# GpSimd makes no low parts of weights: VectorE makes them all before the mixes for r

## The edit

GpSimd's subtractions of weights are gone, and with them the separate semaphore for wk 1 and 2. VectorE makes wk 0 before the last state, and wk 1 to 3 and wr 0 and 1 after it, ahead of the mixes for r; the four pieces of wv come behind these mixes and before the first square. A low part of xk moves one pair of chunks earlier. ScalarE makes wk 1 before it fades the last state, the rest of wk and wr between and around the last two evictions, and all of wv behind the first steps of the mixes for r instead of between the later relus. TensorE waits for the pieces of wk in order, and for all of wv at once.

```diff
@@ gpsimd
-            def low(w, raw, i, hi, lo):
-                pool.wait_ge(hi, i + 1)
-                cols = slice(i * PIECE, (i + 1) * PIECE)
-                nc.gpsimd.tensor_tensor(w[1][:, cols], raw[:, cols], f32(w[0][:, cols]), ALU.subtract).then_inc(lo, 1)
...
-            for i in (0, 3):
-                low(wk, wk_raw, i, wk_hi, wk_lo)
-            for i in range(2):
-                low(wr, wr_raw, i, wr_hi, wr_lo)
-            for i in range(4):
-                low(wv, wv_raw, i, wv_hi, wv_lo)
@@ scalar
             high(wk, wk_raw, 0, wk_here, wk_hi)
             fade(9)
             mix_high(0, 3, 0)
+            high(wk, wk_raw, 1, wk_here, wk_hi)
             fade(10)
+            for i in range(2, 4):
+                high(wk, wk_raw, i, wk_here, wk_hi)
             evacuate_x(4)
-            for i in range(1, 3):
-                high(wk, wk_raw, i, wk_here, wk_hi)
-            evacuate_x(5)
-            high(wk, wk_raw, 3, wk_here, wk_hi)
             for i in range(2):
                 high(wr, wr_raw, i, wr_here, wr_hi)
+            evacuate_x(5)
             for k in range(KT):
                 mix_part(0, k, 1)
+            for i in range(4):
+                high(wv, wv_raw, i, wv_here, wv_hi)
...
-                    if t == 0 and n >= KT:
-                        high(wv, wv_raw, n - KT, wv_here, wv_hi)
@@ vector
                     mix_low(0, 1, 0)
+                    mix_low(0, 2, 0)
                 if p == 4:
-                    mix_low(0, 2, 0)
                     mix_low(0, 3, 0)
-                if p == 5:
-                    low(wk, wk_raw, 1, wk_hi, wk_lo_mid)
-                    low(wk, wk_raw, 2, wk_hi, wk_lo_mid)
+                    low(wk, wk_raw, 0, wk_hi, wk_lo)
+            for i in range(1, 4):
+                low(wk, wk_raw, i, wk_hi, wk_lo)
+            for i in range(2):
+                low(wr, wr_raw, i, wr_hi, wr_lo)
             for k in range(KT):
                 mix(0, k, 1)
+            for i in range(4):
+                low(wv, wv_raw, i, wv_hi, wv_lo)
@@ tensor
-                if t == 0 and n in (0, 6):
-                    pe.wait_ge(wk_lo, n // 6 + 1)
-                if t == 0 and n in (2, 4):
-                    pe.wait_ge(wk_lo_mid, n // 2)
+                if t == 0 and n % 2 == 0:
+                    pe.wait_ge(wk_lo, n // 2 + 1)
...
                 if m == 0:
                     pe.wait_ge(kk_lo, FT * (t + 1))
-
-                def piece_of_wv(f):
-                    if t == 0 and m == 0 and f % 2 == 0:
-                        pe.wait_ge(wv_lo, f // 2 + 1)
-
+                    pe.wait_ge(wv_lo, 4)
```

More of the change, by code:

```diff
@@ L149, in build @@
             sem(z) for z in "wk_hi wk_lo wr_hi wr_lo wv_hi wv_lo w2_hi w2_lo".split()]
-        wk_lo_mid = sem("wk_lo_mid")
         (xk_part, xk_full, xk_hi, xk_lo, xr_part, xr_full, xr_hi, xr_lo) = [
@@ L703, in _, with three_pass @@
         def _(pe):
-            def three_pass(to, pairs, ahead=None):
+            def three_pass(to, pairs):
                 last = len(pairs) - 1
                 for i, (left, right) in enumerate(pairs):
-                    if ahead:
-                        ahead(i)
                     nc.tensor.matmul(to, left(0), right(0), start=(i == 0), stop=False)
@@ L833, in value @@
                            [(lambda z, f=f: wv[z][:, f * DM + m * P:f * DM + (m + 1) * P], lambda z, f=f: kk[z][:, f, :])
-                            for f in range(FT)], piece_of_wv).then_inc(v_done, 1)
+                            for f in range(FT)]).then_inc(v_done, 1)
             def val(t, m):
```

## What the kernel has to compute

```python
# x: attention output, (2, 768, 512); w_k 512x1024, w_v 1024x512, w_r 512x512
x_prev = np.concatenate([np.zeros((B, 1, D)), x[:, :-1, :]], axis=1)
xk = mu_k * x + (1.0 - mu_k) * x_prev
xr = mu_r * x + (1.0 - mu_r) * x_prev
k = np.maximum(xk @ w_k, 0.0)
v = k * k @ w_v
r = 1.0 / (1.0 + np.exp(-(xr @ w_r)))
x2 = r * v
# then gate = sigmoid(5-tap convolution of x2), out = (gate * (x2 @ w_val)) @ w_out
```

## The kernel as it stood

| what | us |
|---|---|
| median of 3 runs (280.12 to 280.46) | 280.3 |
| the profiled execution's own time | 280.23 |
| its span | 278.4 |
| PE busy | 270.4 (97%) |
| DVE busy | 169.8 (61%) |
| ACT busy | 125.5 (45%) |
| POOL busy | 46.1 (17%) |

### One profiled run, no edit

One profiled execution on the slowest core, in us unless ns is written; L12 is line 12 of the kernel. 1 busy time (PEld: TensorE's weight loads), 2 busy tenths in 40 slices (PEclk: granted clock), 3 DMA queues, 4 the chain that ended last, 5 costly groups with the idle time before them and its releaser, 6 DMA issues.

```text
span 278.4 us, 4259 instructions
## 1 busy us (share of the span) xinstructions
PE 270.4 (97%) x1740; PEld 226.5 (81%) x1740; DVE 169.8 (61%) x249; ACT 125.5 (45%) x223; POOL 46.1 (17%) x34
## 2 busy tenths in 40 slices
PE   8989988999989999999999999999999999999996
PEld 8879867888868888888888888888888888888886
DVE  6756994499979304355786635337977599415000
ACT  2327772869668213456821134659216305412121
POOL 1866790824920000000000000000000000000000
PEclk9999999999999999999999999999999999999999
DMA  6999995000000000000000000250000000310323
GB/s 248 415 392 415 405 408 221 1 0 2 0 0 0 0 2 0 0 0 2 0 0 0 5 0 0 93 211 0 0 0 2 0 0 0 115 38 0 113 78 113
DMA packets 7506, 22.83 MB, mean 82 GB/s; under 512 B 960, under 2 KB 1216, under 8 KB 7488
## 3 DMA queue, kind: packets, MB, share of 16 engines
q1 hardware_dynamic: 7488, 22.57, 21.0%
HBM read 19.42 MB, written 3.15 MB: 81 GB/s over the span
## 4 chain that ended last, share of the span: by engine, by line
PE 75%; DVE 14%; DMA 4%; issue 3%; SPq 2%; ACT 1%; ACTq 0%; DVEq 0%
PE ps L709 24%; PE ps L711 24%; PE ps L710 24%; DMA qk<-in_qk 4%; DVE kk_l L560 3%; DVE xr_f L540 3%; DVE pT L516 2%; DVE xk_f L540 2%; DVE kk_f L555 2%; PE ps L725 1%; PE ps L780 1%; SPq L219 1%; DVE xr_l L546 1%; DVE xk_l L546 1%; ACT wr_h L352 1%
## 5 line engine op out<-in xcount | busy, mean ns | idle before, releaser
L709 PE MATMUL ps<-kk_h,wv_h 128*128 128x512 f32 x96 | 37.5, 390 | 1.1 <-DVE kk_l L560 1.1
L709 PE MATMUL ps<-xk_h,wk_h 128*128 128x512 f32 x96 | 37.6, 392 | 0.0
L710 PE MATMUL ps<-kk_l,wv_h 128*128 128x512 f32 x96 | 37.4, 389 | 0.0
L711 PE MATMUL ps<-xk_h,wk_l 128*128 128x512 f32 x96 | 37.4, 389 | 0.0
L710 PE MATMUL ps<-xk_l,wk_h 128*128 128x512 f32 x96 | 37.4, 389 | 0.0
L711 PE MATMUL ps<-kk_h,wv_l 128*128 128x512 f32 x96 | 37.3, 389 | 0.0
L579 DVE SCALAR_TENSOR_TENSOR gate<-x,prm,gate 128x512 f32<-128x512 f32 x48 | 32.6, 745 | 0.0
L555 DVE SCALAR_TENSOR_TENSOR kk_f<-ps,ring 128x512 f32<-128x512 f32 x24 | 16.5, 687 | 23.8 <-ACT ring L375 23.8
L375 ACT ACTIVATE ring<-ps 128x512 f32<-128x512 f32 x24 | 14.3, 596 | 26.0 <-PE ps L711 26.0
L392 ACT ACTIVATE gate<-x,prm 128x512 f32<-128x512 f32 x12 | 8.6, 724 | 38.3 <-DVE x L565 38.3
L560 DVE TENSOR_TENSOR kk_l<-kk_f,kk_h 128x512 fp32r<-128x512 f32 x24 | 21.2, 882 | 1.8 <-ACT kk_h L379 1.8
(11 more groups left out here) (72 smaller groups left out, 500.5 us busy)
## 6 DMA issues: line engine op xcount, KB each, us to landing
qk<-in_qk SPq DMA_DIRECT2D x12, 512.0 KB, 11.4
kv<-in_kv SPq DMA_DIRECT2D x10, 512.0 KB, 12.4
out<-out_sb SPq DMA_DIRECT2D x11, 256.0 KB, 2.0
wk_raw<-in_w_k SPq DMA_DIRECT2D x4, 512.0 KB, 13.9
wv_raw<-in_w_v SPq DMA_DIRECT2D x4, 512.0 KB, 11.6
wr_raw<-in_w_r SPq DMA_DIRECT2D x2, 512.0 KB, 15.0
w_raw<-in_w_val SPq DMA_DIRECT2D x2, 512.0 KB, 4.4
w_raw<-in_w_out SPq DMA_DIRECT2D x2, 512.0 KB, 6.9
```

The source lines that it names most:

```text
L709: nc.tensor.matmul(to, left(0), right(0), start=(i == 0), stop=False)
L710: nc.tensor.matmul(to, left(0), right(1), start=False, stop=False)
L711: done = nc.tensor.matmul(to, left(1), right(0), start=False, stop=(i == last))
```

## Timing with the edit

The edit saved 0.85% of the run time.

The changed kernel takes 277.95 us (median of 6 runs, 277.44 to 278.86) against 280.38 us (median of 6, 280.12 to 281.18): a ratio of 0.9915, 95% interval 0.9893 to 0.9938, which is 2.4 us less. The profiled execution took 278.86 us and was the slowest of the six, with a span of 277.1 us. TensorE's granted clock is 1.00 from 0 to 260 us.

What follows compares the result with a forecast made beforehand. TensorE, busy 97% of the span, was taken to set the time, so only its idle stretches could be won: 280.3 - 1.4 (state) - 1.1 (kk) = 277.8 us, range 277.2 to 279.3, chance of faster 0.90.

Steps and rivals of the forecast that it cites:

- The first wait: TensorE's 1.6 us wait for a state from VectorE: the state comes 1.5 us earlier, winning about 1.4 us.
- The second wait: TensorE's wait for the last low part of kk ahead of the first value product: all 1.1 us won.
- The work added to VectorE: Eight more pieces, 9.4 us: most fills VectorE's 7.96 us wait before r's mixes; the slowdown that goes pays the rest.
- The way to a slower end: ScalarE's copies, not GpSimd, slow VectorE; r's first product waits about 5 us, time near 283 us; chance of slower 0.04.

## Afterwards

### Why the prediction was right

**The main cause.** The change saves 2.4 us (280.38 to 277.95, ratio 0.9915), because two waits of TensorE for VectorE shrink or go: 1.6 us for the attention's last state and 1.1 us for the last low part of kk ahead of the first value product. Behind the first stood a collision: while GpSimd subtracts, those VectorE instructions that read both operands from SBUF stand still, so two low parts of xk took 3.88 us beside GpSimd's subtraction of wk 0, and 1.57 with that one subtraction moved to VectorE. Behind the second stood squares that began late, for two reasons: ScalarE made three high parts ahead of its share of the mixes for r, and the mixes then took 6.98 us beside GpSimd's subtractions. Each wait has its own part of the change. With only the low part of wk 0 moved from GpSimd to VectorE the kernel took 279.28 us, ratio 0.9963, about 1.0 us less; with only ScalarE's high parts of wk and wr made earlier and all low parts left where they were it took 278.84 us, ratio 0.9953, about 1.3 us less. Together they make 2.4 us, the whole effect ((1 - 0.9963) x 280.4 + (1 - 0.9953) x 280.4 = 1.0 + 1.3); each share is known to some 0.4 us.

**The first wait, forecast 1.4 us: right.** The prediction put a low part of xk and a piece of wk (0.6 + 1.2 us) in the place of 3.88 us, less 0.6 us for a low part set earlier. They took 0.97 + 1.21 us, as the one of xk still met GpSimd's decayed queries. In an execution of the changed kernel with its inputs nearly on time the last state came at 40.67 us instead of 41.92, and the first product with wk at 41.82 instead of 43.07: 1.25 us.

**The second wait, forecast 1.1 us: the size was near, the reason half right.** In the same execution the time from the first product with wk to the last product of the kernel fell from 233.05 to 231.57 us, so this part gave 1.5 us; 0.2 of it lie behind the start of the value product, and no row explains them. The prediction gave two reasons: squares that start 3 to 4 us earlier, and low parts of kk that take 0.6 us once GpSimd leaves wv alone. The first holds: the first square came at 55.78 us instead of 59.47. The second wasn't needed. With wv left on GpSimd and the rest of the change made, low parts of kk took 1.13 and 1.22 us again, and the kernel took 277.62 us, no more than with the whole change. The part for wv alone (its pieces come behind the mixes for r, not before them as the title has it) made the kernel slower: 284.72 us, as four pieces of wv (4.62 us) behind mixes that still took 7.00 us held back the low parts of xr, for which TensorE waited 3.5 us in the execution of 282.93 us.

**What the prediction left out.** It let the squares come earlier because the mixes for r run faster. They also start earlier, as ScalarE is free for them as soon as it has evicted the last attention output. With only ScalarE's order changed the mixes began at 49.61 us instead of 52.56, 2.95 us earlier, and took 3.74 us instead of 6.98. Either is more than the 1.1 us that had to be won, and no run has one without the other. So it is not shown that the collision with GpSimd alone made the second wait.

**The work added to VectorE, forecast to fill its idle time: right.** Of 7.96 us of idle time ahead of the mixes for r 1.72 were left, and the mixes took 2.74 us instead of 6.98. But it was not necessary that VectorE do the work for wr: with the high parts early, GpSimd's own subtractions of wr ended at 50.8 us instead of 57.7, before most of the mixes. What mattered there was when the subtractions and the mixes run, not on which engine the subtractions do.

**The way to a slower end fell.** It blamed ScalarE's copies for the slow stretches. With all the real work as in the changed kernel and eight subtractions on GpSimd that nobody reads, the kernel took 282.06 us, 4.1 us more, wk 0 took 2.91 us instead of 1.21, and TensorE waited 1.8 us for the state and 2.4 us for a low part of xr.

**The range.** It held the median; the executions of the changed kernel lie between 277.44 and 278.86 us. Part of that is when the first inputs land: in the execution of 278.86 us TensorE waited 1.30 us for queries, in one of 277.48 us 0.32 us, and the first product with wk began at 43.19 us in the one and at 41.82 us in the other, 1.37 us apart like the two times.

### What to carry to other kernels

Before work is shared out between VectorE and GpSimd, look at what VectorE does while GpSimd runs: here a GpSimd subtraction of 128x1024 took 2.4 us and could hold VectorE for all of it, though VectorE needs only 1.2 us to do it itself. So either VectorE does it, or GpSimd does it where VectorE idles or works out of PSUM. Making the inputs of such work ready earlier took away one of the two waits here without moving any work (1.3 us). And a change with several parts is best run part by part: the part for wv was worth nothing beside the others (277.62 us without it, 277.95 with it), and did harm alone.

### What the runs showed of the hardware

The prediction said only that VectorE runs slowly in these stretches. The rows show waits for the end of a whole instruction. With wv on GpSimd and the rest of the change made, one GpSimd subtraction ran from 59.96 us to 62.37 (2.41 us), and the low part of kk that VectorE began at 61.79 ended at 62.92 (1.13 us), 0.55 us after it; the next ran from 62.68 to 65.18, and the low part begun at 64.51 ended at 65.73, again 0.55 us after it. By themselves such low parts follow each other 0.60 us apart, so little or nothing of them was done ahead. The Trainium skill, "SBUF — State Buffer", section "Who interferes with whom", has this as a rule: a VectorE instruction with two inputs in SBUF contends with a GpSimd instruction that reads SBUF, and the loser blocks for the whole instruction. These rows agree with it.

The wait meets only some VectorE instructions. The square, which reads one operand from PSUM, took 0.69 us at 61.18 us, in the middle of GpSimd's subtraction, as it did (0.68 us) with GpSimd quiet. The operand decides and not the kind of instruction: the mixes for r are of the same kind, but with both operands in SBUF, and took 6.98 us instead of 2.74. By the same section of the Trainium skill a VectorE instruction with at most one input in SBUF, outside the modes that use two ports, does not contend; these rows agree.

Where both have a row of such instructions they take turns, and hardly more is done than one after the other: three idle subtractions took 8.09 us beside three of VectorE's that took 8.25 us. Each of VectorE's pieces went from 1.16 us (3.48 for three, in the changed kernel) to 2.75 us, and GpSimd's from 1.90 us, the shortest of the eight, to 2.70. The 1.16 and 1.90 us make 3.06, so at most some 0.3 us of a turn of both overlapped.
